# GpSimd's preparation of the second feed-forward's weights, started at chosen steps of the first one

**Trace summary.** The page is one execution under the profiler, slowest core; times in us unless marked ns, Lnnn a source line. Parts: engine busy times, 40 slices in busy tenths (PEclk is TensorE's granted clock), DMA queues, the critical chain, the costliest instruction groups (busy, mean ns, idle before and its releaser), DMA issues.

```text
span 1551.9 us, 20652 instructions
## 1 busy us (share of the span) xinstructions
PE 1504.4 (97%) x7564; PEld 1239.2 (80%) x7564; DVE 928.6 (60%) x1351; ACT 444.9 (29%) x780; POOL 271.0 (17%) x282
## 2 busy tenths in 40 slices
PE   6979999999999999999999999999999999999999
PEld 4757777868787778787878888878898889888987
DVE  6768788787887877878863233442542534525423
ACT  3322232232322322223223232322222322323221
POOL 3868978420000000000000002002002001020000
PEclk9989999999999999999999999999999999999999
DMA  7854665542221312222211010464555475546532
GB/s 224 247 153 142 199 221 172 181 130 54 65 80 49 96 38 80 68 51 92 55 43 55 1 46 37 151 223 174 186 234 209 153 281 197 210 177 264 214 124 107
DMA packets 102060, 212.65 MB, mean 137 GB/s; under 512 B 44656, under 2 KB 48752, under 8 KB 102000
## 3 DMA queue, kind: packets, MB, share of 16 engines
q1 hardware_dynamic: 93552, 178.28, 33.8%
q0 software_dynamic: 8448, 33.56, 6.5%
HBM read 162.53 MB, written 49.28 MB: 136 GB/s over the span
## 4 chain that ended last, share of the span: by engine, by line
PE 85%; DVE 9%; issue 2%; ACT 2%; DMA 1%; SPq 0%; DVEq 0%; ACTq 0%
PE ps L578 45%; PE ps L726 23%; PE ps L747 13%; DVE att L1076 2%; PE ps L603 2%; PE ps L631 1%; ACT fr L825 1%; DVE fr L1103 1%; PE ps L590 1%; DVE g L1095 1%; DVE att L1039 1%; DVE att L1048 1%; DVE fr L1090 1%; DMA io<-x_scratch 1%; DVE att L1036 0%
## 5 line engine op out<-in xcount | busy, mean ns | idle before, releaser
L578 PE MATMUL ps<-fr 128*128 128x512 f32 x3648 | 862.5, 393 | 16.6 <-DVE fr L1090 7.9
L578 PEld LDWEIGHTS ps<-fr 128*128 128x128 f32 x3648 | 676.8, 188 | 174.5 <-issue 16.1
L726 PE MATMUL ps<-fr 128*128 128x448 f32 (+1 forms) x1680 | 352.9, 370 | 2.0 <-issue 2.0
L726 PEld LDWEIGHTS ps<-fr 128*128 128x128 f32 x1680 | 315.2, 188 | 37.2 <-issue 3.2
L747 PE MATMUL ps<-fr 128*128 128x512 f32 x864 | 199.4, 389 | 0.0
L373 POOL TENSOR_TENSOR att<-fr 128x896 f32<-128x896 f32 (+1 forms) x5 | 10.9, 2173 | 1018.5 <-DMA fr<-y_scratch 1018.5
L747 PEld LDWEIGHTS ps<-fr 128*128 128x128 f32 x864 | 162.2, 188 | 33.1
L1090 DVE TENSOR_TENSOR fr<-g,fr 128x512 fp32r<-128x512 f32 x144 | 110.2, 766 | 101.1 <-ACT fr L825 101.1
L1095 DVE TENSOR_TENSOR g<-g,ps 128x512 f32<-128x512 f32 x144 | 98.4, 683 | 117.6 <-ACT g L825 116.4
L825 ACT ACTIVATE att<-ps 128x448 f32<-128x448 f32 (+4 forms) x226 | 100.5, 460 | 218.7 <-PE ps L726 133.2
L825 ACT ACTIVATE fr<-g 128x512 fp32r<-128x512 f32 x144 | 91.0, 632 | 251.5 <-DVE g L1095 249.4
(11 more groups left out here) (68 smaller groups left out, 871.5 us busy)
## 6 DMA issues: line engine op xcount, KB each, us to landing
fr<-w_w_sums_scratch SPq DMA_DIRECT2D x80, 896.0 KB, 5.7
fr<-w_w_out_split_scratch SPq DMA_DIRECT2D x40, 512.0 KB, 8.2
w_w_sums_scratch<-fr POOLq DMA_DIRECT2D x16, 896.0 KB, 4.6
att<-in_k SPq DMA_DIRECT2D x32, 288.0 KB
att<-in_v SPq DMA_DIRECT2D x32, 288.0 KB
att<-in_q SPq DMA_DIRECT2D x64, 144.0 KB
x_scratch<-att SPq DMA_DIRECT2D x32, 288.0 KB, 2.1
io<-x_scratch SPq DMA_DIRECT2D x9, 1024.0 KB, 5.4
```

What stands on the lines that cost most here:

```text
L578: last = pe.matmul(dst, s_, m_, start=start and j == 0 and e == 0, stop=stop and j == len(terms) - 1 and e == 2)
L726: done = pe.matmul(dst, st, mv, start=i < 3 and j == 0 and e == 0, stop=j == 1 and e == 2, skip_group_check=True)
```

**Old kernel.**

| what | before |
|---|---|
| measured, median of 3 runs | 1552.37 us |
| profiled execution, own time | 1553.55 us |
| span of the profiled execution | 1551.9 us |
| TensorE matmul busy | 1504.4 us, 97% |
| VectorE busy | 928.6 us, 60% |
| ScalarE busy | 444.9 us, 29% |
| GpSimd busy | 271.0 us, 17% |
| chain that ended last | TensorE 85%, VectorE 9% |

**Task.**

```python
k_p = k.reshape(B, H, Sp, 8, D).mean(axis=3)        # B, H, S, D = 8, 8, 576, 64
v_p = v.reshape(B, H, Sp, 8, D).mean(axis=3)
attn = softmax(q @ k_p.T / sqrt(D))                 # with 1e-9 added to the row sum
x = (attn @ v_p), heads side by side                # 4608 x 512
h = x @ w_in                                        # 512 x 2048, the first feed-forward
y = np.maximum(0.01 * h, h) @ w_out                 # 2048 x 512
a, b = y @ w1, y @ w2                               # 512 x 1024 each, the second one
out = ((a * b) @ w3) @ w_out                        # 1024 x 1024, 1024 x 512
```

**Change tried.** Each piece of `prep` and of `split_wf` waits, before it starts, until TensorE has finished a chosen step of `first`. With 16 steps to a tile, the pieces of `prep` wait for steps 6, 8 and 10 of tile 0 and then for steps 2, 4, 6, 8 and 10 of tiles 1 to 3 (the last one step 6 of tile 3); those of `split_wf` for steps 2, 4, 6 and 8 of tiles 4 and 5. No piece waits for a step in the last third of a tile. Loads of a piece are still issued behind the piece two before it.

```diff
             for n in range(2 * STEPS2):
+                tile, place = (0, n + 2) if n < 3 else divmod(n + 2, 5)
+                pool.wait_ge(first_done, STEPS * tile + 2 * place + 2)
                 prep(n)
                 if n + 2 < 2 * STEPS2:
                     load_prep(n + 2)
             for e in (0, 1):
                 pool.wait_ge(fold_stored[e], DMA * F2 // P // 2)
             for f in range(STEPS2):
+                pool.wait_ge(first_done, STEPS * (4 + f // 4) + 2 * (f % 4) + 2)
                 split_wf(f)
```

**Predicted.** TensorE was taken as the limit. Of about 4.1 us that GpSimd's pieces cost through VectorE, 2.4 us was to come back, from 1552.4 to 1550.0 us, range 1547.0 to 1553.5 us.

**After the run.** New time over old: 0.9953, so close to no change.

The changed kernel takes 1550.64 us, the median of 22 runs (1545.47 to 1555.43). The kernel before, timed beside it 22 times, takes 1558.17 us (1551.39 to 1565.15); the three runs that were known at the time of the prediction, 1551.95 to 1558.0, lay in the lower half of these. The ratio is 0.9953, with a 95% interval of 0.9939 to 0.9967: 0.47% less, about 7 us; the interval reaches from 0.33% to 0.61%. The profiled execution of the changed kernel took 1550.78 us.

What follows compares the result with a forecast made beforehand.

Steps and rivals of the forecast that it cites:

- The path: In the first feed-forward, GpSimd slows VectorE's subtractions (g 1009 against 693 ns, next input 1160 against 686), releasing TensorE late.
- the dense stretch: GpSimd's unspaced work before the change, some 160 us long; claimed to cost 160/120 of 3.1 us, about 4.1 us.
- The window of 120 us: 180 to 300 us of the kernel before, GpSimd busy 88.59 us, TensorE 115.35 us; GpSimd's cost there put at 3.1 us.
- A little over half comes back: Of the 4.1 us that GpSimd's pieces were estimated to cost, the change was to recover 2.4 us.
- The feared loss: Moved pieces meet steps with full VectorE queues; half of 24 wait some 0.6 us, adding 7 us: 1555.5 us.

**Why the prediction was right in its range and wrong in its size.**

The main cause of the gain: in the kernel before, GpSimd's sums and splits lengthen VectorE's subtractions, and at two tile edges (where one tile of 512 tokens passes into the next) TensorE waits for VectorE. VectorE has no time to spare there: even at an undisturbed edge TensorE waits 1.31 us for it, and at the two disturbed ones it was 3.58 and 2.99 us. The change keeps GpSimd's arithmetic away from every edge. Two kernels with the same back-to-back pieces show that the place matters: with the pieces over before the tile's last third, 1548.32 us; with the pieces across the edges, 1560.19 us; the kernel before beside them, 1556.8 us. A smaller part of the cost lay in mid-tile.

**The path was right.** The prediction said that GpSimd slows VectorE's subtractions and that these release TensorE late. With GpSimd's arithmetic cut to one column and its transfers kept, the subtraction of g fell from 906 to 693 ns, and the kernel took 0.9941 of the time before (0.9919 to 0.9963). The two subtractions whose inputs both lie in SBUF lost the most time, 906 and 1160 ns instead of 693 and 686; the maximum that reads PSUM kept its 680 ns. The Trainium skill, page "SBUF — State Buffer", section "SBUF: two separate sides", states that VectorE and GpSimd hold a shared pair of ports exclusively for a whole instruction, when VectorE's has two SBUF inputs and GpSimd's reads SBUF. This case's traces agree: single subtractions of 0.69 us lasted up to 2.89 us, and that one ended 0.54 us after the GpSimd subtraction of 2.40 us beside it.

**The cost of the dense stretch was too small in the sum.** The prediction took 3.1 us per 120 us from the busy shares and scaled that by a stretch of 160 us to 4.1 us. The pieces ran for 200 us (130.7 to 330.7 us), and from edge to edge four tiles of the kernel before last 415.1 us where four undisturbed ones last 408.6: 6.5 us. In a second trace they last 420.7 us, 12.1 us over, of which the lower clock behind the two edges makes some 4.6 us. The window of 120 us held one disturbed edge and the waits in the middle of a tile; the second disturbed edge, at 312 us, lay behind it. Most of the cost comes in lumps at the edges and does not scale with GpSimd's busy time: the changed kernel's GpSimd is busy for 266.0 us, after 271.0, and its tiles show no such cost.

**"A little over half comes back" was wrong: practically all of it does.** The prediction let the moved pieces go on costing something in every step that they meet. They slow the subtraction there (752 ns, after 693 with GpSimd idle), but TensorE does not wait for it: three tiles with pieces took 102.15 or 102.16 us each, as long as a tile with GpSimd idle. The median says the same: the changed kernel is about 7 us below the kernel before, and the kernel before without GpSimd's arithmetic is 7.2 us below it.

**Whether the spacing was needed is only half answered.** Back-to-back pieces, released at step 2 of a tile, cost some 0.4 us a group or nothing. Yet the back-to-back pieces of the kernel before also made TensorE wait in mid-tile, 0.94 us in one trace and 4.67 us in another, with subtractions of up to 2.20 and 2.55 us there; beside the groups released at step 2 none took more than 1.23 us. What makes this difference is open: no run moves the pieces within a step.

**The feared loss did not come.** The prediction's other side, full VectorE queues in twelve of the 24 moved steps at 0.6 us each, would have made it 1555.5 us. In the changed kernel's trace no moved piece brings such a wait: from 140 to 720 us TensorE waits for VectorE at the edges alone.

**The number was close with the wrong change, by luck.** Predicted were 1550.0 us, a change of 2.4 us; measured are 1550.64 us, a change of about 7 us (ratio 0.9953, 0.9939 to 0.9967). The prediction set out from 1552.37 us, the median of three runs of which two were among the fastest three of 22; the 22 runs have a median of 1558.17 us. The two errors, a gain too small and a start too low, nearly cancel. The prediction also put the gain under 0.5%: the measured 0.47% is, but with an interval of 0.33% to 0.61% this is not settled.

**The clock.** The traces of the two kernels differ by just 2.8 us, since the changed kernel's execution twice lost 1.6 us to TensorE's lower level (1.2 GHz, a granted clock of 0.5) behind an edge, and that of the kernel before never did in these tiles. Over all runs whose clock is known the mean clocks are alike, 0.9924 for the changed kernel and 0.9914 to 0.9921 for two sets of the kernel before. Runs with a mean clock of 0.991 to 0.993 have medians of 1550.8 us (changed, 12 runs) and 1557.7 us (before, 13 runs), so most of the gain is there at the same clock. A part may still be clock: at a disturbed edge of a second trace of the kernel before the lower clock cost 3 us instead of 1.6. How the 7 us divide between the waits at the edges, those in mid-tile and the clock stays open.

**What to carry to other kernels.**

Work of a helper engine that slows another engine costs most where that engine has no slack: find these places in the timeline of the engine that waits, and keep the helper's arithmetic off them. Do not take slack elsewhere for granted: a second trace of the same kernel showed waits in mid-tile that the first hardly had. Measure such a cost from one recurring mark to the next (a tile's edge) and compare with an undisturbed period, not by busy shares of a window that cuts the lumps. And before a change of half a per cent is forecast, take the base from more than three runs.

**What was not expected of the hardware.**

TensorE's clock fell to its lower level behind a tile edge in some executions and not in others, with the same 1.31 us of idle time at the edge (0.39 and 0.92 us): the changed kernel's trace shows it at the edges of tiles 0 and 4, and the full clock at those of tiles 1, 2 and 3. The twelve products behind such an edge took 4.6 us instead of 3.0, and behind disturbed edges (2.4 to 3.9 us of idle time) 4.3 to 5.5 us where the clock fell. The runs spread with it: the changed kernel's four at a mean clock of 0.988 or 0.989 took 1553.2 to 1555.4 us, its three at 0.996 or 0.997 1545.5 to 1548.4 us. It is not the whole spread: the kernel before took 1555.2 to 1565.1 us in six runs at a mean clock of 0.991.
